# Attention in groups of two row tiles, with the slot probabilities inside the first expert tile

### Which function is being tuned?

```python
# attention: batch 4, 8 heads, 576 rows, head dimension 64
cum = np.cumsum(np.maximum(s, 0.0), axis=-1)
bias = -(cum[:, :, :, None] - cum[:, :, None, :])
scores = np.where(causal, -1e9, q @ k.T / 8 + np.minimum(bias, 0.0))
attn = np.exp(scores - scores.max(-1)); attn /= attn.sum(-1) + 1e-9
x = attn @ v                                   # then (4, 576, 512)
# experts: 8, hidden size 1024
logits = x @ w_gate                            # gate by sigmoid(x @ w_local)
e = prev_e if local_gate >= 0.5 and s > 0 else argmax(logits[b, s])
out[b, s] = softmax(logits[b, s])[e] * (relu(x @ w1[e]) @ w2[e])
```

### Which lines change?

Attention goes in 40 groups of two row tiles (tiles 0 and 1, 2 and 3, then tile 4 with tile 0 of the next pair, and so on). In a group TensorE makes all its products of the full array first (transposes of q and k where due, transposes of probabilities, output rows), then the scores of both tiles, then the values of both. Two tiles share the bank of the values and that of the output rows, and small tiles also share the banks of the transposed probabilities. One eviction then takes both tiles' values, and VectorE makes it where ScalarE did. The row sums are inverted for two tiles at once. In the routing, the products that filled TensorE's waits with 128 by 128 tables become 128 by 512 products of the weights, 18 more of them follow the token lists, and the slot probabilities move behind the first expert tile's transposes.

```diff
-T_LAG, V_LAG, O_LAG = 2, 4, 5
+T_LAG, O_LAG = 2, 3
+GROUPS = TILES // 2
...
+def turned_in(group):
+    if group % NT == 0 and group:
+        return 2 * group // NT
+    if group % NT == 2:
+        return (2 * group + 1) // NT
+    return PAIRS
+
+def together(group):
+    return group % NT in (0, 2)
...
         @block.scalar
-            for g in range(TILES + V_LAG):
...
-                if g >= V_LAG:
-                    evict_values(*divmod(g - V_LAG, NT))
-                if T_LAG <= g < TILES + T_LAG:
-                    evict_probs(*divmod(g - T_LAG, NT))
-                if g < TILES:
-                    exp(*divmod(g, NT))
+            for group in range(GROUPS + T_LAG):
+                if turned_in(group) < PAIRS:
+                    round_first(turned_in(group) - 1)
+                if group >= T_LAG:
+                    evict_probs(group - T_LAG)
+                for g in (2 * group - 1, 2 * group):
+                    if 0 <= g < TILES:
+                        exp(*divmod(g, NT))
...
         @block.vector
+            def evict_values(group):
+                dve.wait_ge(v_ps, 2 * group + 2)
...
+                    nc.vector.tensor_copy(oT[i % 2][:, P * t:P * t + width], ps_v[:, 0:width]).then_inc(v_out, 1)
...
+            for group in range(GROUPS + O_LAG):
+                turned = turned_in(group)
+                if turned < PAIRS:
+                    evict_qk(turned, first_slot(group - 1))
+                if group >= O_LAG:
+                    invert_sums(group - O_LAG)
+                    scale_rows(group - O_LAG)
+                if turned < PAIRS:
+                    evict_qk_end(turned)
+                if group < GROUPS:
+                    for g in (2 * group, 2 * group + 1):
+                        scores_with_bias(*divmod(g, NT))
...
+                if T_LAG <= group < GROUPS + T_LAG:
+                    evict_values(group - T_LAG)
...
         @block.tensor
-            for g in range(TILES + O_LAG):
-                i, t = divmod(g, NT)
-                if g < TILES:
-                    scores(i, t)
-                    if t == 3 and i + 1 < PAIRS:
-                        turn_qk(i + 1)
-                if V_LAG <= g < TILES + V_LAG:
-                    weighted_values(*divmod(g - V_LAG, NT))
-                if O_LAG <= g < TILES + O_LAG:
-                    output_rows(*divmod(g - O_LAG, NT))
-                if T_LAG <= g < TILES + T_LAG:
-                    turn_probs(*divmod(g - T_LAG, NT))
+            for group in range(GROUPS + O_LAG):
+                turned = turned_in(group)
+                if turned < PAIRS:
+                    turn_qk(turned, first_slot(group - 1), group)
+                turning = T_LAG <= group < GROUPS + T_LAG
+                if turning:
+                    turn_first(group - T_LAG)
+                if group >= O_LAG:
+                    for g in (2 * (group - O_LAG), 2 * (group - O_LAG) + 1):
+                        output_rows(*divmod(g, NT))
+                if turning:
+                    turn_second(group - T_LAG)
+                if turned < PAIRS:
+                    turn_qk_end(turned, group)
+                if group < GROUPS:
+                    for g in (2 * group, 2 * group + 1):
+                        scores(*divmod(g, NT))
+                if turning:
+                    for g in (2 * (group - T_LAG), 2 * (group - T_LAG) + 1):
+                        weighted_values(*divmod(g, NT))
...
 def routing(...):
...
+        def keep_busy(n):
+            for j in range(n):
+                a = 4 * WC
+                nc.tensor.matmul(ps_prob[:, :], weights[:, a:a + P], weights[:, a + BANK:a + 2 * BANK], start=True, stop=True)
...
-        keep_running(20)
+        keep_busy(20)
         for c in range(BT):
...
         ins.then_inc(p_step, 1)
+        keep_busy(18)
+
+    def slot_probabilities(pe):
         pe.wait_ge(prob_in_ready, 2)
         for c in range(BT):
             ins = nc.tensor.matmul(ps_prob[:, 0:2 * TW], in_row[:, c, :], prob_in[:, c, :, :], start=(c == 0), stop=(c == BT - 1))
         ins.then_inc(p_step, 1)
...
 def experts(...):
...
         def second_product(i):
             rank1 = rank_of(i)
             pe.wait_ge(wb_ready, rank1)
             if i:
                 pe.wait_ge(y_done, i)
+            else:
+                pe.wait_ge(routed["prob"], 1)
...
         def tile(i):
...
                 ins.then_inc(t_ps, 1)
+            if i == 0:
+                slot_probabilities(pe)
```

More of the change, by code:

```diff
@@ L50, in later, with first_slot, slot_of, fills @@
     return not isinstance(i, int) or i > 0
-T_LAG, V_LAG, O_LAG = 2, 4, 5
+T_LAG, O_LAG = 2, 3
 PART = HD + GATES
 TILES = PAIRS * NT
-SLOT_OF = [1, 0, 1, 0, 0]
-QK_SLOT = 1
+GROUPS = TILES // 2
+SUMS = 8
 def rows_of(t):
     return (0,) if t == NT - 1 else (0, 1)
+def first_slot(group):
+    return (group + NT - 2) // NT % 2
+def slot_of(g):
+    return first_slot(g // 2) ^ g % 2
+def turned_in(group):
[6 more added lines that the diff above has]
+    return group % NT in (0, 2)
+def fills(group):
+    return 4 * group - 2 * sum(together(n) for n in range(group))
 def nth(i, t, h):
@@ L95, in attention @@
     negmax = sb("negmax", [P, 2, NT, 2])
-    sums = sb("sums", [P, 2, NT, 2])
-    rsum = sb("rsum", [P, 2, NT, 2])
+    sums = sb("sums", [P, SUMS, 2])
+    rsum = sb("rsum", [P, SUMS, 2])
     s_rows = sb("s_rows", [BATCH * HEADS, SEQ])
@@ L118, in attention @@
     cleared, relued, cum_done, cumT_ps, cumT_done = (sem(x) for x in ("cleared", "relued", "cum_done", "cumT_ps", "cumT_done"))
+    sums_set = sem("sums_set")
     turner_zeroed, turner_done, mask_done = sem("turner_zeroed"), sem("turner_done"), sem("mask_done")
@@ L275, in exp @@
             def exp(i, t):
+                if NT * i + t == 0:
+                    act.wait_ge(sums_set, 1)
                 for h in rows_of(t):
@@ L279, in exp @@
                     nc.scalar.activation(pr, pr, ACT.Exp, scale=-1.0, bias=negmax[:, i % 2, t, h:h + 1],
[L280 to L300, removed]
+                                         accum_out=sums[:, (NT * i + t) % SUMS, h:h + 1]).then_inc(exp_done, 1)
+            def evict_probs(group):
+                n = fills(group)
+                i, t = divmod(2 * group, NT)
+                if group:
+                    act.wait_ge(v_ps, 2 * group)
+                if together(group) and t == 0:
+                    for h in range(2):
+                        act.wait_ge(p_ps, n + h + 1)
+                        cols = slice(BANK * h, BANK * h + KEYS[0] + KEYS[1])
+                        nc.scalar.copy(pT[0][:, cols], ps_p[:, cols]).then_inc(p_out, 1)
+                elif together(group):
+                    act.wait_ge(p_ps, n + 1)
+                    nc.scalar.copy(pT[0][:, 0:BANK], ps_p[:, 0:BANK]).then_inc(p_out, 1)
+                    act.wait_ge(p_ps, n + 2)
+                    nc.scalar.copy(pT[0][0:LAST, BANK:BANK + P], ps_p[0:LAST, BANK:BANK + P])
+                    nc.scalar.copy(pT[0][:, BANK + P:BANK + 3 * P], ps_p[:, BANK + P:BANK + 3 * P]).then_inc(p_out, 1)
+                else:
+                    for m in range(2):
+                        for h in range(2):
+                            act.wait_ge(p_ps, n + 2 * m + h + 1)
+                            rows, width = (P, KEYS[t + m]) if t + m < END else (LAST if h else P, P if h else BANK)
+                            cols = slice(BANK * h, BANK * h + width)
+                            nc.scalar.copy(pT[m][0:rows, cols], ps_p[0:rows, cols]).then_inc(p_out, 1)
@@ L306, in _ @@
             act.dma_start(ident, tables_in[:, 0:P]).then_inc(ident_in, 16)
-            for g in range(TILES + V_LAG):
[L308 to L311, removed]
-                if g >= V_LAG:
-                    evict_values(*divmod(g - V_LAG, NT))
-                if T_LAG <= g < TILES + T_LAG:
-                    evict_probs(*divmod(g - T_LAG, NT))
-                if g < TILES:
-                    exp(*divmod(g, NT))
+            for group in range(GROUPS + T_LAG):
[6 more added lines that the diff above has]
+                        exp(*divmod(g, NT))
+            round_first(PAIRS - 1)
         @block.vector
@@ L326, in scores_with_bias @@
                     if i:
-                        dve.wait_ge(p_ps, nth(i - 1, t, h))
+                        dve.wait_ge(p_ps, fills((NT * (i - 1) + t) // 2 + 1))
                     out, b = (probs_end, bias_end) if t == END else (probs[h][t], bias[h][t])
                     nc.vector.tensor_tensor_reduce(
-                        out=out[:, :], in0=b[:, :], in1=ps_s[SLOT_OF[t]][:, BANK * h:BANK * h + KEYS[t]], scale=1.0, scalar=BIG,
+                        out=out[:, :], in0=b[:, :], in1=ps_s[slot_of(NT * i + t)][:, BANK * h:BANK * h + KEYS[t]], scale=1.0, scalar=BIG,
@@ L331, in scores_with_bias, with evict_qk @@
                         op0=ALU.add, op1=ALU.min, accum_out=negmax[:, i % 2, t, h:h + 1]).then_inc(biased, 1)
-            def evict_qk(i):
```

(229 more changed lines are left out.)

5 lines of the change are left out of this document (1 added, 4 removed).

### Where does the old version spend its time?

How to read it: one execution, slowest core, us unless ns; L and a number is a source line. 1 busy time by engine, 2 the same in 40 slices (tenths; PEclk the granted TensorE clock), 3 DMA queues, 4 the chain that set the end, 5 groups by cost and what they waited for, 6 DMA issues and landing times.

```text
span 1032.0 us, 16506 instructions
## 1 busy us (share of the span) xinstructions
PE 1002.1 (97%) x5721; PEld 795.6 (77%) x5721; DVE 436.5 (42%) x1078; ACT 316.0 (31%) x798; POOL 365.5 (35%) x514
## 2 busy tenths in 40 slices
PE   6999999997899999999999979999999999999998
PEld 3677677666777877777777759888888888888887
DVE  5777677776344444444444435422121212212111
ACT  4777777771203322213200016411101111110110
POOL 4877777640777765547400024310010001000000
PEclk9999999999699999999999999999999999999999
DMA  7776555611576544435301433010020002001001
GB/s 169 179 192 163 142 148 148 154 46 49 165 253 194 177 138 144 140 119 175 103 22 52 153 112 143 2 62 1 1 73 9 1 1 82 1 1 42 1 1 41
DMA packets 119395, 97.86 MB, mean 95 GB/s; under 512 B 83762, under 2 KB 86195, under 8 KB 119316
## 3 DMA queue, kind: packets, MB, share of 16 engines
q1 hardware_dynamic: 99604, 54.45, 19.1%
q10 hardware_dynamic: 16272, 29.43, 9.6%
q0 software_dynamic: 3440, 12.91, 4.1%
HBM read 79.52 MB, written 17.54 MB: 94 GB/s over the span
## 4 chain that ended last, share of the span: by engine, by line
PE 73%; DVE 2%; DMA 1%; issue 0%; POOL 0%; ACT 0%; DVEq 0%; POOLq 0%
PE ps_hm L1293 19%; PE ps_ym L1309 15%; PE ps_h L982 14%; PE ps_y L997 14%; PE ps_z L1309 4%; PE ps_t L1018 2%; PE ps_z L1003 2%; PE ps_x L958 1%; PE ps_ut L1279 1%; PE ps_prob L710 0%; DMA x<-ys_dram,slot_flat 0%; PE ps_u L1270 0%; DVE in_row L637 0%; DVE x L1175 0%; PE ps_ym L1319 0%
## 5 line engine op out<-in xcount | busy, mean ns | idle before, releaser
L805 POOL TENSOR_TENSOR weights<-xw_raw,weights 128x512 fp32r<-128x512 f32 x112 | 143.6, 1291 | 72.2 <-ACT weights L866 70.5
L1193 DVE SCALAR_TENSOR_TENSOR hT_lo<-ps_hm,hT_hi 128x512 fp32r<-128x512 f32 (+1 forms) x80 | 51.0, 638 | 251.4 <-ACT hT_hi L1248 251.3
L982 PE MATMUL ps_h<-weights,xT_hi 128*128 (+1 forms) x400 | 140.3, 432 | 3.4 <-issue 1.8
L1248 ACT ACTIVATE hT_hi<-ps_hm 128x512 fp32r<-128x512 f32 (+1 forms) x80 | 44.4, 555 | 296.2 <-PE ps_hm L1293 296.1
L997 PE MATMUL ps_y<-weights,hidT_hi 128*128 (+1 forms) x400 | 128.1, 401 | 1.9 <-DVE hidT_lo L941 1.9
L866 ACT CAST weights<-xw_raw 128x512 fp32r<-128x512 f32 x112 | 68.9, 620 | 193.0 <-DMA xw_raw<-in_w 108.0
L1114 POOL DMA_INDIRECT x<-ys_dram,slot_flat x18 | 17.1, 948 | 292.2 <-DMA out_y<-x 182.7
L1293 PE MATMUL ps_hm<-uT_hi,wa_hi 128*128 128x512 f32 (+1 forms) x320 | 119.7, 374 | 0.4 <-DVE wa_lo L1150 0.4
L1293 PE MATMUL ps_hm<-uT_lo,wa_hi 128*128 128x512 f32 (+1 forms) x320 | 117.9, 369 | 0.0
L1293 PE MATMUL ps_hm<-uT_hi,wa_lo 128*128 128x512 f32 (+1 forms) x320 | 117.9, 368 | 0.0
L982 PEld LDWEIGHTS ps_h<-weights,xT_hi 128*128 128x128 f32 x400 | 75.6, 194 | 29.9 <-issue 15.0
(11 more groups left out here) (192 smaller groups left out, 1703.0 us busy)
## 6 DMA issues: line engine op xcount, KB each, us to landing
xw_raw<-in_w ACTq DMA_DIRECT2D x112, 256.0 KB, 2.8
cum_bc<-cum_dram SPq DMA_DIRECT2D x32, 288.0 KB, 3.7
ys_dram<-ys SPq DMA_DIRECT2D x25, 256.0 KB, 2.8
out_y<-x SPq DMA_DIRECT2D x18, 256.0 KB, 2.1
q_raw<-in_q SPq DMA_DIRECT2D x32, 128.0 KB, 2.6
k_raw<-in_k SPq DMA_DIRECT2D x32, 128.0 KB, 2.5
v_raw<-in_v SPq DMA_DIRECT2D x32, 128.0 KB, 2.5
pre_raw<-in_w SPq DMA_DIRECT2D x16, 256.0 KB, 3.6
```

Source lines behind the costliest of these rows:

```text
L805: nc.gpsimd.tensor_tensor(piece(rank, p, 1), w_raw[(k - 1) % RAW], piece(rank, p, 0), ALU.subtract).then_inc(raw_used, 1)
L982: ins = nc.tensor.matmul(ps_h[half][:, :], x[:, xc], weights[:, w], start=(c == 0 and j == 0), stop=(c == DC - 1 and j == 2))
L1193: nc.vector.scalar_tensor_tensor(hT_lo[g % RING][:, 0:w], ps_h[g % 2][:, 0:w], 0.0, hT_hi[g % RING][:, 0:w], ALU.max, ALU.subtract).then_i ...
L1248: nc.scalar.activation(hT_hi[g % RING][:, 0:w], ps_h[g % 2][:, 0:w], ACT.Relu).then_inc(h_hi_done, 1)
```

### How long did it take before?

| | |
|---|---|
| median of three runs | 1031.31 us (1029.24 to 1032.79) |
| the profiled execution | 1033.77 us, span 1032.0 us, granted clock 0.99 |
| TensorE busy | 1002.1 us, 97% of the span |
| VectorE / ScalarE / GpSimd busy | 436.5 / 316.0 / 365.5 us |
| attention on TensorE, first to last product of it | 6.69 to 237.8 us |
| routing, to the first expert product | 237.8 to 265.34 us |

### What happened to the run time?

Change in run time: -0.67%.

The changed kernel takes 1025.76 us (median of 8 runs, 1022.97 to 1026.56) against 1032.43 us (median of 8 runs): a ratio of 0.9933, 95% interval 0.9917 to 0.9949. It is faster by 6.7 us, a third of the 20 us that were forecast. The profiled execution took 1026.06 us, its span is 1024.2 us against 1032.0 us.

The account below looks back on a forecast made before the run. The prediction took TensorE to bound the attention stage. It summed 21 us from fewer runs of one array shape, less 5 us for new waits, plus 4 us from routing, to 20 us saved: 1011 us, between 1001 and 1026.

Parts of the forecast that it names:

- the 20 us that were forecast: Whole kernel: the predicted gain, 21 − 5 + 4 us, for a time of about 1011 us.
- TensorE bounds the attention: Attention stage: TensorE is busy for all 13.83 us of a head pair, ScalarE 10.46, VectorE 9.93, GpSimd 9.91.
- 7.5 runs fewer save 1.3 us a pair: Attention: fifteen runs a pair become about 7.5, each saving 0.17 to 0.2 us; 21 us in all.
- The idle time of 0.17 us: Attention: idle time shown by the weight loads that open a run of another array shape, taken as a run's cost.
- 5 us for new waits: Attention: taken off for VectorE evicting values behind its score work, two tiles sharing a bank, and a longer pipeline tail.
- The sum 21 − 5 + 4: Whole kernel: attention's saved runs, less new waits, plus routing, give 20 us, so about 1011 us.
- 4 us from the routing and the first tile: Routing: slot-probability products move into the first expert tile's 1.82 us idle time, wide products fill waits; 4 us if clock stays up.
- The case for a slower kernel: Attention: four-eviction ring and VectorE's longer queue cost TensorE over 1.6 us a pair; about 1037 us; slower by over 0.3%: 0.08.
- the forecast's count: Attention: fifteen runs of one array shape in a pair before, about 7.5 after, over sixteen pairs.

### Why was the prediction right in its direction and wrong in its size?

The main cause: once one wait of ScalarE is out of the way, the change gives some 17 us, and 9.9 us of that were lost to this wait at the start of the attention. The new order of ScalarE puts the rounding of a piece of expert weights ahead of the eviction of the first transposed probabilities. Its load lands at 27.7 us, so ScalarE waits 9.12 us, TensorE idles for 6.67 us behind it, and its granted clock is 0.62 in the 5 us that follow. With that rounding alone moved behind group 3 the kernel took 1015.84 us in place of 1025.76 (1032.79 us is the kernel before, run beside it), and the idle time was gone.

The Trainium skill, TensorE: Matmul & The Clock Gate, section "Architectural detail: the array is 16× 32×32, not 1× 128×128", says that ScalarE's queue is strictly first in, first out. The trace agrees: the copy that TensorE waited for starts at 28.24 us, right behind the rounding.

The steps one by one:

- *TensorE bounds the attention.* Right: over two steady pairs it is busy for all of 25.36 us, the other engines for 18 to 19.4 us.
- *A run, that is products of one array shape in a row, has a fixed cost of 0.17 to 0.2 us, and 7.5 runs fewer save 1.3 us a pair.* The mechanism and the price are right, the gain is somewhat high. Putting two runs back into each group, and nothing else, cost 0.35 us in each group whose scores are of whole tiles, or 0.175 us for a run; it cost 9.8 us in all, which made the kernel slower than the one before. A steady pair without waits gained 1.1 us (13.78 us, the mean of 14 pairs before, against 12.68), that is 0.147 us for each of the 7.5 runs. The forecast counted all runs alike; in the groups with scores of the 64-row tile, which are of another array shape, the same reordering cost 0.25 us and saved 0.16. That this explains the whole gap is not shown. The idle time of 0.17 us that the forecast also named belongs to the weight loads, which overlap the products, and by itself shows no cost.
- *5 us for new waits: VectorE evicting the values, the shared bank, the longer tail.* About right for what it names: 14 pairs took 181.4 us, 3.8 us more than at the 25.36 us for two without a wait, with waits of TensorE of up to 0.4 us for VectorE's eviction among them, and the tail lost 0.8 us.
- *The sum 21 − 5 + 4: the saved runs, less the new waits, plus the routing.* This step failed: it counted the steady state and the tail, and put the start of the attention at nothing. The start cost 9.9 us of the kernel's time. The diff showed ScalarE's loop with the rounding ahead of the evictions in group 2; the forecast read the loop for its steady order and did not ask when the first load lands.
- *4 us from the routing and the first tile.* About right up to the first tile's second product (3.8 us), but 1.7 us were lost again at the fourth tile's rows. ScalarE's rounding of weights now waits 3.62 us for the slot probabilities, GpSimd's weight splits wait for that rounding, and the gather of the rows, which GpSimd issues behind them, came only 2.6 us earlier. With the old routing under the new attention that wait for rows was absent, and the kernel took 1026.88 us against 1025.76, which is not clear of noise.
- *The case for a slower kernel: the shared bank and VectorE's longer queue make TensorE wait for over 1.6 us in each pair.* It did not come: waits cost 0.27 us a pair (3.8 us over 14 pairs).

The Trainium skill, TensorEngine Tiling (Array Packing), section "Key Properties", says that a change of tiling mode drains TensorE. The runs here show no drain as such; they show that a change of array shape has a price, 0.175 us for a run in the groups whose scores are of whole tiles.

### What carries over to other kernels?

When a loop is regrouped, walk its first two or three passes engine by engine, with the times at which the first loads land: here a rounding that waited for a slow load cost the kernel 9.9 us where the eviction of the first probabilities stood behind it in the same engine's order, and TensorE 0.66 us in the kernel before, where it stood behind those evictions. Put such work behind the urgent evictions of its pass. When a result is made later, as the slot probabilities were, look for every engine that waits for it. Where the array is packed in several shapes, order products by shape; here the 120 runs saved by the forecast's count were worth 0.147 us each, and an added run cost 0.175 us in the groups whose scores are of whole tiles.

### What did the runs show that was not expected?

An idle stretch of TensorE cost more than itself: 6.67 us of waiting made 8.75 us, since the products that followed ran for about 5 us at a granted clock of 0.62 (twelve value products took 1.55 us in place of 0.88). In the routing, with wide products in the wait, the granted clock was 1.00 up to the first expert product, where it had been 0.50 in the stretch before that product; yet it fell within the first expert tile (0.76 over that product). With the rounding of the weights moved behind group 3 it was 0.80 over the 8.6 us ahead of that tile's transposes and 1.00 over its first product; what makes the difference was not tried.
